# One guard addition and one reciprocal for every two of the first eight attention units

### Which function is being tuned?

```python
B, H, S, D = q.shape                                # 4, 8, 576, 64
scores = np.matmul(q, k.transpose(0, 1, 3, 2)) / np.sqrt(D)
rel = pos[:, None] - pos[None, :]
mask_plain = (rel >= 0) & (rel < 32)                # heads 0 to 3
mask_dil = (rel >= 0) & (rel < 128) & (rel % 4 == 0)  # heads 4 to 7
scores = np.where(masks[None], scores, -1e9)
attn = np.exp(scores - np.max(scores, -1, keepdims=True))
attn = attn / (np.sum(attn, -1, keepdims=True) + 1e-9)
attn_out = np.matmul(attn, v)                       # then heads side by side: x (4, 576, 512)
theta = x @ w_theta
y = einsum('ts,bsd->btd', w_tok_r, x * cos(theta)) + einsum('ts,bsd->btd', w_tok_i, x * sin(theta))
u = x + y
x = u + np.maximum(u @ w_ch, 0)
h = np.maximum(x @ w_in, 0);  u, v = halves of h
v_s = einsum('ts,bsd->btd', w_spatial, (v - mean(v)) / sqrt(var(v) + 1e-6)) + b_spatial
out = (u * v_s) @ w_out
```

### Which lines change?

For units 0 to 7 the sum is taken for each unit as before; the guard addition and the reciprocal run once for two units, over both slots of `den` and `rden`, behind the sum of the odd unit. They then raise their semaphores by two. GpSimd's normalising of an even unit waits for the same count as before. From unit 8 on everything stays for each unit alone.

```diff
+        PAIRED = 8
...
             def sums(t):
                 dve.wait_ge(exp_ready, t + 1)
                 nc.vector.tensor_reduce(den[:, t % 2, :], probs[:, t % RP], AX.X, ALU.add).then_inc(sum_ready, 1)
+                if t >= PAIRED:
+                    reciprocals(t, slice(t % 2, t % 2 + 1), 1)
+                elif t % 2:
+                    reciprocals(t, slice(0, 2), 2)
+
+            def reciprocals(t, units, n):
+
                 dve.wait_ge(sum_ready, t + 1)
-                nc.vector.tensor_tensor(den[:, t % 2, :], den[:, t % 2, :], guard[:, :].to_broadcast([P, NJ]), ALU.add).then_inc(den_ready, 1)
+                nc.vector.tensor_tensor(den[:, units, :], den[:, units, :], guard[:, :, None].to_broadcast([P, n, NJ]), ALU.add).then_inc(den_ready, n)
                 dve.wait_ge(den_ready, t + 1)
                 if t >= 2:
                     dve.wait_ge(probs_ready, t - 1)
-                nc.vector.reciprocal(rden[:, t % 2, :], den[:, t % 2, :]).then_inc(rden_ready, 1)
+                nc.vector.reciprocal(rden[:, units, :], den[:, units, :]).then_inc(rden_ready, n)
```

### What does the profiler show before the change?

How to read it: one execution, slowest core, us unless ns; L and a number is a source line. 1 busy time by engine, 2 the same in 40 slices (tenths; PEclk the granted TensorE clock), 3 DMA queues, 4 the chain that set the end, 5 groups by cost and what they waited for, 6 DMA issues and landing times.

```text
span 519.2 us, 10137 instructions
## 1 busy us (share of the span) xinstructions
PE 506.3 (98%) x4281; PEld 459.6 (89%) x4281; DVE 275.9 (53%) x509; ACT 227.9 (44%) x401; POOL 95.1 (18%) x65
## 2 busy tenths in 40 slices
PE   7889999999999999999999999999999999999996
PEld 3668888889889998999999899899998989989995
DVE  5898667686665515577136627245252363705250
ACT  3788624576453746373025542324223046224221
POOL 1678512027200640223005000000000000000000
PEclk9999999999999999999999999999999999999999
DMA  8996344024300100303014000200002000020002
GB/s 273 322 264 181 115 135 124 1 69 133 104 2 1 47 24 1 83 0 82 1 39 140 1 1 0 83 1 0 1 21 81 1 2 0 2 82 0 1 13 90
DMA packets 14285, 32.73 MB, mean 63 GB/s; under 512 B 1696, under 2 KB 2080, under 8 KB 14240
## 3 DMA queue, kind: packets, MB, share of 16 engines
q1 hardware_dynamic: 13952, 31.79, 20.3%
q10 hardware_dynamic: 288, 0.30, 0.2%
HBM read 27.36 MB, written 4.72 MB: 62 GB/s over the span
## 4 chain that ended last, share of the span: by engine, by line
PE 93%; DVE 3%; DMA 2%; POOL 0%; issue 0%; ACT 0%; DVEq 0%
PE psum L934 28%; PE psum L936 27%; PE psum L935 27%; PE psum L926 3%; PE psum L911 2%; PE psum L964 2%; PE psum L898 2%; PE psum L1020 2%; DMA vv<-v_dram 2%; DVE probs L693 1%; PE psum L891 1%; DVE rowmax L689 1%; DMA near<-near_dram 1%; POOL probs L457 0%; DVE den L698 0%
## 5 line engine op out<-in xcount | busy, mean ns | idle before, releaser
L934 PE MATMUL psum<-w_tok_hi,z_hi 128*128 128x288 f32 x288 | 87.3, 303 | 0.0
L936 PE MATMUL psum<-w_tok_hi,z_lo 128*128 128x288 f32 x288 | 84.8, 294 | 0.0
L935 PE MATMUL psum<-w_tok_lo,z_hi 128*128 128x288 f32 x288 | 84.8, 294 | 0.0
L934 PEld LDWEIGHTS psum<-w_tok_hi,z_hi 128*128 128x128 f32 x288 | 54.0, 188 | 1.1
L935 PEld LDWEIGHTS psum<-w_tok_lo,z_hi 128*128 128x128 f32 x288 | 54.1, 188 | 0.0
L936 PEld LDWEIGHTS psum<-w_tok_hi,z_lo 128*128 128x128 f32 x288 | 54.0, 188 | 0.0
L757 DVE TENSOR_TENSOR xT<-psum,xT 128x288 f32<-128x288 f32 x32 | 14.5, 455 | 47.7 <-PE psum L936 47.7
L468 POOL TENSOR_TENSOR z_lo<-trig,z_hi 128x1152 fp32r<-128x1152 f32 (+1 forms) x11 | 28.5, 2595 | 57.8 <-ACT z_hi L546 57.6
L934 PE MATMUL psum<-w_sp_hi,vn_hi 128*128 128x288 f32 x128 | 38.5, 301 | 0.0
L935 PE MATMUL psum<-w_sp_lo,vn_hi 128*128 128x288 f32 x128 | 37.7, 295 | 0.0
L935 PE MATMUL psum<-o_lo,w_in_hi 128*128 128x288 f32 x128 | 37.7, 295 | 0.0
(11 more groups left out here) (147 smaller groups left out, 1225.7 us busy)
## 6 DMA issues: line engine op xcount, KB each, us to landing
qk<-qk_dram SPq DMA_DIRECT2D x24, 416.0 KB, 4.9
vv<-v_dram SPq DMA_DIRECT2D x24, 288.0 KB, 4.2
stage<-w_dram SPq DMA_DIRECT2D x20, 256.0 KB, 3.0
out_dram<-result SPq DMA_DIRECT2D x16, 256.0 KB, 2.0
stage<-w_dram SPq DMA_DIRECT2D x14, 288.0 KB, 5.3
out_dram<-result SPq DMA_DIRECT2D x4, 128.0 KB, 2.3
bias<-w_dram SPq DMA_DIRECT2D x1, 288.0 KB, 2.7
near<-near_dram ACTq DMA_DIRECT2D x1, 224.0 KB, 4.5
```

The lines of the kernel that those rows point to most:

```text
L934: nc.tensor.matmul(out, sh, mh, start=(first and i == 0), stop=False)
L935: nc.tensor.matmul(out, sh, ml, start=False, stop=False)
L936: last = nc.tensor.matmul(out, sl, mh, start=False, stop=(final and i == len(steps) - 1))
```

### How fast was the old version?

| what | value |
|---|---|
| median time of 3 runs | 522.12 us |
| profiled execution: its time, its span | 520.94 us, 519.2 us |
| TensorE matmul busy | 506.3 us (98%) |
| VectorE busy | 275.9 us (53%) |
| ScalarE busy | 227.9 us (44%) |
| GpSimd busy | 95.1 us (18%) |
| chain that ended last: TensorE, VectorE, DMA | 93%, 3%, 2% of the span |

### What was predicted before the run?

The prediction took a latency loop across VectorE, GpSimd and TensorE to bound the front: 2.0 us for each of four pairs, 8.0 us, plus 0.2 us in each of the last two, +8.4 us, giving 530.5 us, range 528.5 to 533.

### Did it help?

Change in run time: +3.0%.

The change makes the kernel 3% slower: 537.5 us median of four runs (536.77 to 539.98) against 521.96 us (four runs of the kernel before, one more than at the time of the forecast), ratio 1.0305, 95% interval 1.0287 to 1.0322. That is 15.5 us lost, where 8.4 us were forecast. The profiled execution is the longest of the four, 539.98 us with a span of 538.2 us, 19.0 us above the span before; its rows show more of the loss than the median has.

The account below looks back on a forecast made before the run.

Parts of the forecast that it names:

- the direction and the mechanism: Front loop: even unit's reciprocal comes behind the next sum, delaying scores and first theta tile; +8.4 us, slower 0.94.
- the clock was left out of the sum: TensorE's longer pauses: a lower clock, should they bring one, would add to the loss; no size given.
- the loop at full clock: Front, one loop for two units across VectorE, GpSimd and TensorE: 7.57 us against 5.60 us before.
- centring and sum: VectorE, part of the two-unit loop: centring of t+3 1.47 us, then sum of t+2 0.67 us.
- from the end of the sum's entry in the chain to GpSimd's start: VectorE's guard and reciprocal ahead of GpSimd's normalising, taken as 0.49 us in the two-unit loop.
- A third term: GpSimd normalises two units in one burst with a weight split between: estimated 0.2 us in each of the last two pairs.
- The saving that was no saving: VectorE: one guard and one reciprocal fewer per pair, saving at most 2 us over four pairs.

### Why the time rose by nearly twice what was forecast

**The main cause.** The even unit of each pair is normalised a step later, TensorE's scores stand behind its turn, and so TensorE waits 3.2 to 3.8 us for GpSimd four times in the front. These waits cost twice. They make the loop of two units longer by themselves: with filler matmuls in the pauses, which hold the granted clock at 1.0, the kernel took 530.86 us, 9.6 us above the kernel before. And without the fillers the granted clock falls to 0.50 in each pause of the profiled execution, so that the turns, scores and values behind it take nearly twice as long on the path; that adds some 6 us and brings the time to 537.5 us, 15.5 us above. The ratios, 1.0184 and 1.0305, lie clear of each other's intervals.

**Right: the direction and the mechanism.** The forecast said that the reciprocal of the even unit moves behind the next unit's sum, with the next-but-one unit's centring (its maximum, and the subtraction of it) ahead of it; that the scores behind its turn carry the delay back to VectorE; and that the delay reaches the first theta tile and is not given back. The trace shows it: the odd units' maxima wait 4.2 to 4.3 us for scores where they waited 0.25 to 0.52 us, and the maximum of unit 9 begins 18.91 us later in an execution whose span is 19.0 us longer. When the turn was put behind the scores, with the reciprocals as late as before, the time fell to 526.07 us.

**Wrong: the clock was left out of the sum.** The forecast named it in half a sentence as something that would add to the loss, gave it no size, and let the range end at 533 us. Its own loop contained the pauses: about 2 us more of waiting in each pair, on an engine that had waited at most 1.28 us for GpSimd there. The profile shows the price in the turns, 0.86 us at a clock of 1.0 and 1.52 us at 0.50. With both turns, both scores and one set of values on the path of a pair, the loop from the maximum of unit 7 to that of unit 9 took 10.68 us in the profiled execution, and 8.14 us with the clock held. The Trainium skill, "TensorE: Matmul & The Clock Gate", section "HAM oscillation — how this bites in real kernels", tells of such a case: waits between bursts of matmuls throttle the array again each time, and the next burst starts slow. This case's trace agrees: the clock fell in all four pauses, and the stretches in which TensorE was busy throughout, 15 to 20 us and 25 to 30 us, ran at 0.50.

**Off in size: the loop at full clock.** The forecast took 7.57 us for a pair (two units), against 5.60 us before; with the clock held by fillers it took 8.14 us. Two terms were short. From the scores of the odd unit to the maximum of the next even unit the forecast took the way over VectorE, centring and sum, 1.47 + 0.67 = 2.14 us. But on TensorE the values and the turn of earlier units stand between the two units' scores, and 0.85 + 0.79 + 0.82 = 2.46 us of values, turn and scores with their gaps is the longer of the two. And from the end of the sum's entry in the chain to GpSimd's start it took 0.66 us (28.69 - 27.36 - 0.67) instead of 0.49 us, which the forecast read from a guard and a reciprocal for one unit. These two make 0.49 of the 0.57 us. A third term, 0.4 us for the weight split that GpSimd does between the two normalisings, came to nothing: with the clock held the odd unit's normalising ended at 32.17 us (31.02 + 1.15), 0.1 us ahead of its turn, which waited for TensorE's own work. In all the waits cost 9.6 us instead of 8.4 us, which the range would have held.

**The saving that was no saving.** Four guards and four reciprocals fewer leave VectorE 0.9 us less busy in the whole kernel, and none of it shortens the path. With the clock held, guards and reciprocals for each unit alone, but just as late, took 529.83 us, 1.0149 of the kernel before (1.0131 to 1.0167), the shared form 530.86 us and 1.0184 (1.0167 to 1.0201). These intervals touch, and the two ran on different chips; the traces say the same. The unit that matters is the even one, already late. With reciprocals for each unit alone, GpSimd started 1.12 us behind the start of the odd unit's sum, with the shared ones 1.43 us: 0.12 us because the shared guard must wait until the odd unit's sum has landed, and 0.19 us because the instructions over two units start later and take longer (before the change it was 1.24 us). So the shared instruction itself adds to the loss, about 0.3 us a pair by the traces: the maximum of unit 9 begins 1.18 us sooner in the single form, counted from the first maximum.

**What stays open.** How much the clock costs differs from run to run: the four runs of the changed kernel had mean clocks between 0.975 and 0.983, and the two lower ones include the longest time. What sets when the clock falls was not tried, nor why the instructions over two units start later.

### What carries over to other kernels?

Merging two small instructions of neighbouring units makes the first unit wait for the second; look at what stands behind the first unit in another engine's program order before counting the instructions saved, and time the merged form by its start and its successor's start, not by its own duration. When a change lengthens a loop that TensorE is part of, work out the pause that it gives TensorE, and add to the sum what the turns, scores and values on the path would take at half clock. Fillers in the pauses then separate the two costs in one run.

### What had not been expected of the hardware

The length of a pause alone does not tell whether or when the clock falls. In the kernel with the turn behind the scores, TensorE waited 2.39 us ahead of the first late turn, and that turn ran at full speed in 0.83 us; later it waited 1.78 us, and the turn took 1.52 us:

```profile
13.99 0.83 PE L920 MATMUL psum<-ident,probs 128*96 128x128 f32 x6 [2.39 <-POOL probs L459]
...
26.34 1.52 PE L920 MATMUL psum<-ident,probs 128*96 128x128 f32 x6 [1.78 <-POOL probs L459]
```

With guard and reciprocal for each unit alone, both late, and no fillers, the four pauses were 3.29, 2.93, 3.02 and 3.02 us. The clock fell within the second only. Behind the other three the turn still ran in 0.83 to 0.87 us, and the clock fell to 0.50 about 0.7 to 1.6 us after the turn's start, in the midst of TensorE's work.

On VectorE the durations of the rows do not show all that the wider form costs. The guard over 12 columns took 0.17 us, as over 6, and the reciprocal 0.23 us against 0.19 us; yet from the sum's start to GpSimd's start the form over two units took 1.43 us and the single one 1.24 us, each waiting for the sum just ahead of it.
